# Starting the second batch's loads before the first batch's attention is finished, and reordering the first batch's two softmaxes

### Which function is being tuned?

```python
# x (8, 8, 512, 64), state (8, 8, 32, 64)
scores = scale * x @ state^T            # softmax over the 32 slots: "row softmax"
xread = softmax(scores) @ state
scores2 = scale * state @ x^T           # softmax over the 512 rows: the slots' softmax
sread = softmax(scores2) @ x
attn_out = concatenate([xread, sread], axis=2)   # rows, then slots, of each batch

xn = x / sqrt(mean(x * x) + 1e-06) * rms_g       # (4608, 512)
g = xn @ w_gate                                  # w_gate, w_val (512, 1536)
x = (g * sigmoid(g) * (xn @ w_val)) @ w_out      # w_out (1536, 512)

# then: rows with x @ w_skip > 0 get x + gate_w * relu(x @ w1[e]) @ w2[e] of their best expert e
```

### What does the change do?

On SP, the second batch's columns are issued once batch 0's `st` matmuls have read the first batch's, and pieces 8 to 17 behind them without the wait for all of batch 0's matmuls; only the second batch's rows keep that wait. On DVE, batch 0's slot maxima (`slot_max`) go behind the row softmax, and `slot_sum` behind the splits of the normalised rows. On ACT, the slots' exponential of batch 0 (`st`) goes behind the row reads and the squares, and ACT takes two of the four chunks of squares instead of one. On PE, the slots' transposes (`a2t`) go one behind the squares and one behind `turn_in`. DVE also makes the low parts of pieces 1 and 2 behind `mean_squares` instead of ahead of the squares.

```diff
@@ -20,7 +20,8 @@
 ATT_DVE = ["m2", "n2", "nt", "m1", "sub", "eps2", "r2", "s1", "eps1", "r1", "a1", "at"]
 
 ATT_PE_0 = ["st", "xr0", "xr1", "a2t", "srp"]
-ATT_ACT_0 = ["e2", "e1", "xr0", "xr1", "a2", "sr"]
+ATT_ACT_0 = ["e1", "xr0", "xr1", "e2", "a2", "sr"]
+ATT_DVE_0 = ["nt", "m1", "sub", "s1", "eps1", "r1", "a1", "at", "m2", "n2", "eps2", "r2"]
 
 
 def build(nc, x_rows, x_cols, state, state_cols, w_gate, w_val, w_out, rms_g, w_skip, w_router, w1, w2, router_rows, out):
...
@@ -407,9 +408,10 @@
                 elif seg == "xr":
                     pe.wait_ge(att_ldx[g], (n + 1) * (1 + HG) * 16)
                     pe.wait_ge(att_dve[g], at_dve(n, "at"))
-                    pe.wait_ge(att_act[g], at_act(n, "e2" if together else "sr"))
+                    if not together:
+                        pe.wait_ge(att_act[g], at_act(n, "sr"))
                     for c in range(CH):
-                        for q, ps in enumerate((ps_b, ps_a)):
+                        for q, ps in enumerate((ps_b, ps_c)):
                             heads = slice(q * PR * NS, (q + 1) * PR * NS)
                             last = pe.matmul(ps[:, c * P:(c + 1) * P], scf[heads, c * P:(c + 1) * P], sd[heads, :],
                                              start=True, stop=True)
@@ -432,6 +434,8 @@
                     pe.wait_ge(xt_lo, k_at(t, k - 2))
                 elif k == 0 and t >= 2:
                     pe.wait_ge(rt, rt_at(t - 2, "place"))
+                elif t == 0 and k % 2 == 0:
+                    pe.wait_ge(att_act[k // 2], at_act(0, "e2"))
                 for c in range(chunks_of(t)):
                     if k == 0:
                         pe.wait_ge(att_nrm, c_at(t, c))
@@ -533,17 +537,18 @@
             keep_busy(4)
             pe.wait_ge(att_dve[0], at_dve(0, "s1"))
             keep_busy(3)
-            for seg in ("xr", "a2t"):
-                for g in range(G):
-                    att(0, g, seg, together=True)
+            for g in range(G):
+                att(0, g, "xr", together=True)
             keep_busy(5)
             pe.wait_ge(att_sq_dve, 2)
             keep_busy(4)
+            att(0, 0, "a2t", together=True)
             pe.wait_ge(att_ms, 1)
             keep_busy(4)
             pe.wait_ge(const_ld, 3 * 16)
             for k in range(KD):
                 turn_in(0, k)
+            att(0, 1, "a2t", together=True)
             for t in range(B):
                 front(t)
                 for f in range(1, FC):
@@ -686,7 +691,7 @@
                 scf, e2, sn, a2, st_m, st_s, st_2, ps_a, ps_b = group_bufs[g * together]
                 ps_c = ps_o[2 + g] if together else ps_a
                 if seg == "st":
-                    act.wait_ge(att_dve[g], at_dve(n, "nt"))
+                    act.wait_ge(att_dve[g], at_dve(n, "nt" if n else "n2"))
                     act.activation(e2, ps_a[:, :], ACT.Exp, bias=st_2[:, 1:2], scale=SCALE,
                                    accum_out=st_2[:, 2:3]).then_inc(att_act[g], 1)
                 elif seg == "nat":
@@ -715,8 +720,8 @@
                         act.wait_ge(att_act[g], at_act(n, "xr1"))
                 else:
                     act.wait_ge(slot8_ld, B * 16)
-                for c in range(chunks_of(n)) if n else [2]:
-                    scrap = soft[:, c % 2, :] if n else xat2[:, 0, :]
+                for c in range(chunks_of(n)) if n else (2, 3):
+                    scrap = soft[:, c % 2, :] if n else (xat, xat2)[c % 2][:, 0, :]
                     if n and c >= 2:
                         act.wait_ge(att_sq, sq_at(n, c - 2))
                     act.activation(scrap, xn[:, c, :], ACT.Square, accum_out=ss[:, c:c + 1]).then_inc(att_sq, 1)
@@ -786,20 +791,21 @@
                 hidden(t, 0)
                 gate(t, 1)
 
-            for seg in ("st", "nat"):
-                for g in range(G):
-                    att(0, g, seg, together=True)
+            for g in range(G):
+                att(0, g, "nat", together=True)
             for b in range(3):
                 weight_high(b)
             for g in range(G):
                 att(0, g, "xr", together=True)
             squares(0)
+            weight_high(3)
             for g in range(G):
-                att(0, g, "a2t", together=True)
-            weight_high(3)
+                att(0, g, "st", together=True)
+            att(0, 0, "a2t", together=True)
             act.wait_ge(const_ld, 3 * 16)
             for k in range(KD):
                 split_in(0, k)
+            att(0, 1, "a2t", together=True)
             for b in range(KD, N_FIRST - KD):
                 weight_high(b)
             for t in range(T):
@@ -919,11 +925,25 @@
                 def after(step):
                     dve.wait_ge(done, at_dve(n, step))
 
-                if seg == "st":
-                    dve.wait_ge(att_pe[g], at_pe(n, "st"))
+                def slot_max():
                     dve.tensor_reduce(st_2[:, 0:1], ps_a[:, :], AX, ALU.max).then_inc(done, 1)
                     after("m2")
                     dve.tensor_scalar(st_2[:, 1:2], st_2[:, 0:1], -SCALE, None, ALU.mult).then_inc(done, 1)
+
+                def slot_sum():
+                    dve.wait_ge(att_act[g], at_act(n, "e2"))
+                    dve.tensor_scalar(st_2[:, 2:3], st_2[:, 2:3], EPS_SUM, None, ALU.add).then_inc(done, 1)
+                    after("eps2")
+                    dve.reciprocal(st_2[:, 3:4], st_2[:, 2:3]).then_inc(done, 1)
+
+                if seg == "slot_max":
+                    slot_max()
+                elif seg == "slot_sum":
+                    slot_sum()
+                elif seg == "st":
+                    dve.wait_ge(att_pe[g], at_pe(n, "st"))
+                    if not together:
+                        slot_max()
 
                     dve.transpose(sn, ps_a[:, :]).then_inc(done, 1)
                 elif seg == "nat":
@@ -933,10 +953,8 @@
                     dve.tensor_tensor(sn3, sn3, st_m[:, :].unsqueeze(2).broadcast_to([P, CH * HG, NS]),
                                       ALU.subtract).then_inc(done, 1)
                 elif seg == "a2t":
-                    dve.wait_ge(att_act[g], at_act(n, "e2"))
-                    dve.tensor_scalar(st_2[:, 2:3], st_2[:, 2:3], EPS_SUM, None, ALU.add).then_inc(done, 1)
-                    after("eps2")
-                    dve.reciprocal(st_2[:, 3:4], st_2[:, 2:3]).then_inc(done, 1)
+                    if not together:
+                        slot_sum()
                     dve.wait_ge(att_act[g], at_act(n, "e1"))
                     dve.tensor_reduce(st_s[:, :], sn3, AX, ALU.add).then_inc(done, 1)
                     after("s1")
@@ -951,16 +969,13 @@
                     dve.transpose(scf, sn).then_inc(done, 1)
 
             def squares_first():
-                for i, c in enumerate((0, 1, 3)):
-                    if i == 0:
-                        for g in range(G):
-                            dve.wait_ge(att_act[g], at_act(0, "xr1"))
-                    if i >= 2:
-                        dve.wait_ge(att_sq_dve, i - 1)
-                    dve.scalar_tensor_tensor(out=product[:, i % 2, :], in0=xn[:, c, :], scalar=1.0, in1=xn[:, c, :],
+                for g in range(G):
+                    dve.wait_ge(att_act[g], at_act(0, "xr1"))
+                for c in range(2):
+                    dve.scalar_tensor_tensor(out=product[:, c, :], in0=xn[:, c, :], scalar=1.0, in1=xn[:, c, :],
                                              op0=ALU.mult, op1=ALU.mult,
                                              accum_out=ss[:, c:c + 1]).then_inc(att_sq_dve, 1)
-                dve.wait_ge(att_sq_dve, 3)
+                dve.wait_ge(att_sq_dve, 2)
 
             def mean_squares(n):
                 C = chunks_of(n)
@@ -1184,15 +1199,20 @@
             for g in range(G):
                 att(0, g, "a2t", together=True)
                 att(0, g, "a1t", together=True)
-            for b in range(3):
-                weight_low(b)
+            for g in range(G):
+                att(0, g, "slot_max", together=True)
+            weight_low(0)
             squares_first()
             mean_squares(0)
+            weight_low(1)
+            weight_low(2)
             normalise(0)
             weight_low(3)
             dve.wait_ge(const_ld, 3 * 16)
             for k in range(KD):
                 split_in(0, k)
+            for g in range(G):
+                att(0, g, "slot_sum", together=True)
             for b in range(KD, N_FIRST - KD):
                 weight_low(b)
             for t in range(T):
@@ -1509,6 +1529,17 @@
                 load_cols(n)
                 load_rows(n)
 
+            def load_second():
+
+                for g in range(G):
+                    sp.wait_ge(att_pe[g], at_pe(0, "st"))
+                load_cols(1)
+                for b in range(2 * KD, N_FIRST - KD + LOADS_AHEAD):
+                    load_block(b)
+                for g in range(G):
+                    sp.wait_ge(att_pe[g], len(ATT_PE))
```

(12 more changed lines are left out.)

### Where does the old version spend its time?

How to read it: one execution, slowest core, us unless ns; L and a number is a source line. 1 busy time by engine, 2 the same in 40 slices (tenths; PEclk the granted TensorE clock), 3 DMA queues, 4 the chain that set the end, 5 groups by cost and what they waited for, 6 DMA issues and landing times.

```text
span 1259.3 us, 19868 instructions
## 1 busy us (share of the span) xinstructions
PE 1229.5 (98%) x6468; PEld 1005.3 (80%) x6469; DVE 714.2 (57%) x1589; ACT 440.4 (35%) x712; POOL 87.0 (7%) x113
## 2 busy tenths in 40 slices
PE   7999999999999999999999999999999989999997
PEld 5778878877887887788788778888898778888785
DVE  6564386367448637735763764474437544664545
ACT  4553343333343423334333333212324322342322
POOL 1000000100100010010010001001010101111111
PEclk9999999999999999999999999999999989999999
DMA  5627312421521351242143213323463652543621
GB/s 172 244 96 274 127 51 81 126 85 51 172 87 55 108 162 51 68 157 100 52 142 115 68 51 102 102 67 93 159 214 76 216 171 60 192 146 121 200 60 45
DMA packets 82648, 148.52 MB, mean 118 GB/s; under 512 B 21487, under 2 KB 40431, under 8 KB 82448
## 3 DMA queue, kind: packets, MB, share of 16 engines
q1 hardware_dynamic: 63840, 124.58, 31.0%
q0 software_dynamic: 6640, 17.49, 4.1%
q10 hardware_dynamic: 12096, 5.51, 1.8%
HBM read 117.75 MB, written 34.13 MB: 121 GB/s over the span
## 4 chain that ended last, share of the span: by engine, by line
PE 90%; DVE 3%; issue 2%; DMA 2%; ACT 1%; SPq 1%; ACTq 0%; DVEq 0%; POOL 0%; POOLq 0%
PE ps_v L453 8%; PE ps_g L453 7%; PE ps_v L455 7%; PE ps_v L454 7%; PE ps_o L474 7%; PE ps_o L475 7%; PE ps_o L476 7%; PE ps_g L455 7%; PE ps_g L454 7%; PE ps_o L642 3%; PE ps_o L644 3%; PE ps_o L643 3%; PE ps_g L620 2%; PE ps_g L621 1%; PE ps_g L622 1%
## 5 line engine op out<-in xcount | busy, mean ns | idle before, releaser
L1026 DVE TENSOR_TENSOR hraw<-ps_g,hraw 128x512 f32<-128x512 f32 (+1 forms) x108 | 71.4, 661 | 188.2 <-ACT hraw L758 187.4
L453 PE MATMUL ps_v<-weights_sb 128*128 128x512 f32 (+1 forms) x432 | 167.0, 386 | 2.6 <-DVE hraw L1032 1.9
L453 PE MATMUL ps_g<-weights_sb 128*128 128x512 f32 (+1 forms) x432 | 167.6, 388 | 1.5 <-DVE hraw L1026 1.1
L766 ACT ACTIVATE h_hi<-hraw 128x512 fp32r<-128x512 f32 (+1 forms) x108 | 65.7, 608 | 291.3 <-DVE hraw L1032 273.8
L455 PE MATMUL ps_g<-weights_sb 128*128 128x512 f32 (+1 forms) x432 | 163.8, 379 | 0.0
L454 PE MATMUL ps_g<-weights_sb 128*128 128x512 f32 (+1 forms) x432 | 163.6, 379 | 0.0
L455 PE MATMUL ps_v<-weights_sb 128*128 128x512 f32 (+1 forms) x432 | 163.6, 379 | 0.0
L454 PE MATMUL ps_v<-weights_sb 128*128 128x512 f32 (+1 forms) x432 | 163.4, 378 | 0.0
L474 PE MATMUL ps_o<-weights_sb,h_hi 128*128 128x512 f32 x408 | 160.3, 393 | 0.0
L1049 DVE SCALAR_TENSOR_TENSOR product<-y,wrb 128x512 f32<-128x512 f32 x252 | 159.6, 682 | 0.0
L475 PE MATMUL ps_o<-weights_sb,h_hi 128*128 128x512 f32 x408 | 158.9, 390 | 0.0
(11 more groups left out here) (250 smaller groups left out, 1910.8 us busy)
## 6 DMA issues: line engine op xcount, KB each, us to landing
weights_sb<-wo_split SPq DMA_DIRECT2D x96, 512.0 KB, 3.6
wrb<-in_w SPq DMA_DIRECT2D x24, 512.0 KB, 6.6
xt_in<-in_x_cols SPq DMA_DIRECT2D x16, 512.0 KB, 4.3
xa<-in_x_rows SPq DMA_DIRECT2D x16, 512.0 KB, 4.4
out<-y SPq DMA_DIRECT2D x8, 1024.0 KB, 6.0
wo_split<-weights_sb SPq DMA_DIRECT2D x12, 512.0 KB, 3.5
xres<-sorted_rows POOLq DMA_DIRECT2D x21, 257.0 KB, 3.0
xr<-sorted_rows ACTq DMA_DIRECT2D x84, 64.0 KB, 2.2
```

The lines of the kernel that those rows point to most:

```text
L453: pe.matmul(ps[:, 0:w], whi, xhi, start=(k == 0), stop=False)
L766: act.activation(h_part(h_s[0], t, f), hraw[:, 0:w], ACT.Copy).then_inc(h_hi_done, 1)
L1026: dve.tensor_tensor(hraw[:, 0:w], ps_g[:, 0:w], hraw[:, 0:w], ALU.mult).then_inc(gmul, 1)
```

### How long did it take before?

| | |
|---|---|
| measured time, median of 3 (lowest, highest) | 1264.77 us (1264.58, 1265.05) |
| the profiled execution's own time | 1260.86 us |
| its span | 1259.3 us |
| PE busy | 1229.5 us, 98% |
| DVE busy | 714.2 us, 57% |
| ACT busy | 440.4 us, 35% |
| PE's share of the chain that ended last | 90% |
| PE busy in the first of 40 slices (31.5 us) | 7 tenths |
| PE busy in slices 2 to 33 | 9 tenths or more |

### What did the forecast say?

PE, 98% busy, was taken to bound the kernel, so 0.9 us from the head and 1.4 us from the stop summed to 2.3 us, all kept: 1262.5 us, in a range of 1261.3 to 1264.2 us.

### Did it help?

About level: a run takes 0.38% less time than it did.

The changed kernel took 1257.45 us, median of 9 runs (1256.04 to 1262.02), against 1262.31 us, median of 9 runs of the kernel before (1261.38 to 1265.05). The ratio is 0.9962, with a 95% interval of 0.9950 to 0.9974: faster by 0.38%. The medians are 4.9 us apart, where 2.3 us were forecast. The profiled execution of the changed kernel took 1256.88 us.

What follows compares the result with a forecast made beforehand.

Steps and rivals of the forecast that it cites:

- TensorE is the limit and keeps every gain: Whole kernel: PE is 98% busy and unbroken from 36.5 us except short stops, so all 2.3 us is kept.
- The head: Before PE's unbroken run from 36.5 us: 1.6 us from an earlier norm less 0.7 us, so 0.9 us reaches PE.
- an earlier norm: In the head: earlier row reads and fewer squares on DVE start the norm about 1.6 us earlier.
- the slot sums: Ahead of the low parts of pieces 4 to 7 on DVE: four small instructions and gaps cost about 0.7 us.
- the earlier row reads: In the head: with slot maximum, scaling and slot sum behind the row softmax, row reads come about 1.1 us earlier.
- the squares: In the head: DVE loses its third chunk, ACT takes it after another; about 0.5 us of 0.69 us won.
- The stop: PE at 59.16 us, late through ACT's 2.44 us wait for piece 12: goes altogether, worth 1.43 us, summed as 1.4 us.
- The strongest way to the other side: Early loads delay rows or pieces 4 to 7, or moved work holds norm's transposes, about 3 us: 1265.5 us.

Runs made afterwards that it cites:

- run 12: No label but a count: the changed kernel, timed again 12 times beside 17 runs of the kernel before on one chip; 1259.85 us against 1263.10 us.

### Why the prediction had the direction and missed the size

**Main cause of the outcome.** Two things shortened the path of TensorE, which is busy for 98% of the span and keeps what it gains. The first is that weight pieces 12 and up were no longer issued behind the wait for the first batch's attention: ScalarE had stood 2.44 us for piece 12 and TensorE stopped behind it at 59 us. With the load order changed alone the kernel was 2.2 ± 0.6 us faster at the same mean clock (by a straight line through 127 runs, with one price of the clock for all kernels). The second is the shorter way from scores to the norm: with the softmax order changed alone it was 1.2 ± 0.6 us faster. Together that is the 3.35 ± 0.5 us of the whole change at the same clock. The traces agree: counted from the second group's first attention matmul, VectorE comes to its fifth product on a value result (`hraw<-ps_v`, at about 70 us, where it waits for TensorE) after 61.89 us in the kernel before and 58.98 us in the changed one, 2.91 us sooner. The other 1.5 us of the first measured gap of 4.9 us are not explained by either. Where both kernels happened to have a mean clock of 0.9929, in 12 and 17 runs, their medians were 3.25 us apart.

**TensorE is the limit and keeps every gain.** Right. The lead was 2.24 us at 69 us and still 2.24 us at 850 us, and with nine matmuls without use put into the changed kernel at 38 us, 2.17 us in their row, it took 2.5 ± 0.7 us longer.

**The head, forecast at 0.9 us.** Right in size: 1.00 us, taken from the second group's first attention matmul to TensorE's first value matmul of the MLP (`ps_v`): 23.67 us before, 22.67 us after. The sum was 1.6 us for an earlier norm, less 0.7 us for the slot sums now ahead of the low parts. The norm's start came 0.82 us earlier in the changed kernel's trace (23.98 us, not 24.80 us), since the second group's columns happened to land later there (TensorE began on them at 9.96 us, not 9.29 us); without those 0.67 us it is 1.49 us. Within that the earlier row reads gave 1.25 us, not 1.1 us (the squares begin at 20.85 us, not 21.43 us, and the landing is taken out), and the squares gave 0.54 us, not 0.5 us. GpSimd's power between squares and norm, for which the forecast had no term, cost 0.30 us (1.35 us, not 1.05 us). That power took 1.34 or 1.35 us in all five profiles with the new softmax order, in which VectorE makes two low parts meanwhile, and 1.05 us in all three with the old one; no run separates the low parts from the rest of that order. The slot sums cost 0.51 us (29.59 to 30.10 us) and not 0.7 us. These errors cancelled in part, which was luck; the size of the term stands. Which of the moved softmax steps is worth what was not run apart.

**The stop, forecast at 1.4 us: the step that failed.** The forecast was that with the pieces no longer held TensorE's stop at 59 us goes altogether. That mechanism was right: the stop is gone in all five profiles with early pieces and there in all three without. Its size was read from the idle time in the row of the matmul that ended it, 1.43 us, and it was worth 1.91 us: the lead of the changed kernel's trace went from 0.33 us at the first value matmul to 2.24 us behind the stop. What is missing can be read from starts:

- Matmuls follow each other every 0.23 us, but their rows last 0.39 us. The last one ahead of the stop starts at 57.35 us and the next at 59.16 us, 1.81 us apart. Less one pitch of 0.23 us the stop is 1.58 us; the idle time leaves out 0.16 us, by which the row is longer than the pitch.
- After the stop TensorE comes up to its pitch more slowly: the second matmul starts 0.34 us behind the first (59.16, 59.50), which with the one after it makes 0.14 us.
- Late work on ScalarE seems to have cost 0.20 us once before, with no idle time in any row: the kernel before starts an up product at 54.73 us, 0.56 us behind its four transposes, and the changed one at 54.20 us, 0.35 us behind (53.85 us). VectorE's product, which frees the bank, ended at 54.67 us there. The records overlap, so the wait does not show.

The sum is 0.20 + 1.58 + 0.14 = 1.92 us. That the ends of TensorE's rows are not measured is what the Trainium skill's page Perfetto Trace Analysis says, in the section Tensor Engine Instruction (MATMUL, LD_WEIGHTS): the profiler "estimates" the end time. This trace agrees: 0.39 us of row at a pitch of 0.23 us.

With the stop at its true price the sum would have been 0.9 + 1.9 = 2.8 us, and with the head at 1.0 us 2.9 us. That is the 2.91 us of the traces, and it lies within the error of the 3.35 ± 0.5 us.

**The range, 1261.3 to 1264.2 us: the second failure, and the larger part of the miss.** It held no term for the clock and rested on three runs of the kernel before that agreed within 0.5 us. 52 later ones went from 1259.35 to 1266.52 us, with mean clocks of 0.988 to 0.996. At 0.87 us for each 0.001 that is nearly the whole spread. The forecast time was taken from 1264.77 us, and the kernel before had a median of 1262.31 us in the comparison, 2.5 us lower: more than the whole forecast gain. Of the 5.0 us between the forecast 1262.5 us and the measured 1257.45 us, 2.5 us are this base, 0.5 us the stop, 0.1 us the head, about 0.5 us lies within the error of the 3.35 us, and 1.5 us stay unexplained. A range for a difference of 2 to 3 us has to hold the clock's scatter, in the base as in the result.

**The strongest way to the other side** was a collision of the early loads with the rows or with pieces 4 to 7, or a norm held up by the moved work. None was seen: TensorE's wait for the second group's columns (1.29 us) is for loads that were issued ahead of any moved one, and the norm's transposes began at 24.80 us, 0.63 us ahead of the kernel before.

**Open.** Over all runs the changed kernel had a mean clock of 0.9934 and the kernel before 0.9924, about twice the standard error apart (0.0010 ± 0.0010). That would be worth 0.9 us, and it was not there on the chip where both were run 12 and 17 times. For the runs of the kernel before in the first comparison no clock is on record, so the 1.5 us left of its 4.9 us cannot be checked. In the profiles, the clock stayed at its upper level around 897 us in all three profiles of kernels with both parts of the change and no delay (the changed kernel twice, and once with the second batch's columns held back), and fell in the kernel before and in every other variant. But in the same three it fell near the end, to a mean of 0.97, 0.92 and 0.91 over 1220 to 1255 us, where the kernel before and three of the other four variants had 1.00 and the fourth 0.95, and one of them had a lower mean over the whole run (0.993) than the profile of the kernel before (0.995). Whether the change makes falls rarer, only moves them, or these are few profiles, is not settled. Delaying the changed kernel by the nine matmuls did not lower its mean clock over 12 runs (0.9937).

### What carries over to other kernels?

Price a stop of TensorE by the starts of the matmuls on both sides of it, less one pitch, and look for small lags ahead of it that have no idle time; the idle time in the row fell short here (1.43 us of 1.91 us). A load that stands in program order behind a wait it does not need delays whoever needs it, even when the engine with the queue looks free: SyncE had issued piece 11 by 22.05 us, stood until 36.68 us for the first batch's matmuls, issued the second batch's inputs, and came to piece 12 only at 45.43 us; in the changed kernel it came to it at 26.28 us. And before a range is given for a gain of a few tenths of a per cent, list the clocks of all the runs there are; three runs that agree do not show the spread.

### What did the runs show of the hardware?

**The clock fell while TensorE was busy in its rows.** In the profile of the kernel before, the granted clock was 0.50, so 1.2 GHz, from 896 to 898 us, and the changed kernel's lead grew by 1.5 us there. TensorE had no idle time in the rows ahead of it. It ran transposes, then matmuls of 256 columns (not shown), then the logits, matmuls of 9 columns:

```profile
888.46 1.91 PE L486 MATMUL ps_o<-ident,y 128*128 128x128 f32 x16
...
891.63 1.85 PE L493 MATMUL ps_o<-wr,soft 128*128 128x9 f32 x16
893.34 1.93 PE L493 MATMUL ps_o<-wr,xat 128*128 128x9 f32 x16
```

The changed kernel's profile has the same matmuls and no fall there. The Trainium skill's page TensorE: Matmul & The Clock Gate, in the section What's actually happening, calls the clock's window free-running, so that it does not begin with the kernel. The runs agree with this, though none of them varies it by itself: the clock of one kernel fell more in some executions than in others at equal work (mean clocks of 0.991 to 0.996 in nine runs of the changed kernel, 1262.02 to 1256.04 us).

**When a load lands varied by more than the head's gain.** The second group's first attention matmul, which waits for loads issued within the first 5 us, started at 9.96 us in the changed kernel's profile and at 8.87 us in that of the changed kernel with a delay further on, and the first `ps_v` at 32.63 and 31.54 us: 1.09 us at either place, for the same instructions.
